# Scores of the two-head tile as raw fp32 products in four quarters of TensorE

**Profiler page.** One profiled execution on the slowest core, in us unless ns is written; L12 is line 12 of the kernel. 1 busy time (PEld: TensorE's weight loads), 2 busy tenths in 40 slices (PEclk: granted clock), 3 DMA queues, 4 the chain that ended last, 5 costly groups with the idle time before them and its releaser, 6 DMA issues.

```text
span 632.1 us, 13002 instructions
## 1 busy us (share of the span) xinstructions
PE 621.8 (98%) x5236; PEld 560.4 (89%) x5236; DVE 439.2 (69%) x878; ACT 314.5 (50%) x595; POOL 245.5 (39%) x202
## 2 busy tenths in 40 slices
PE   7999999999999999999999999999999999999997
PEld 7867767677767789999999999999999999999997
DVE  4788888888888466734433343349999988888886
ACT  3677776777778634212111033345555645445552
POOL 3876877878779479600000026755100000000000
PEclk9999999999999999999999999999999999999999
DMA  6834426334321024400000003321000100001001
GB/s 201 252 105 146 107 84 188 78 114 135 90 81 68 34 101 181 153 2 2 1 0 1 1 29 111 128 114 53 2 1 1 51 1 1 2 1 51 0 2 50
DMA packets 16365, 42.97 MB, mean 68 GB/s; under 512 B 1841, under 2 KB 3377, under 8 KB 16305
## 3 DMA queue, kind: packets, MB, share of 16 engines
q1 hardware_dynamic: 16304, 42.15, 20.7%
HBM read 31.52 MB, written 2.36 MB: 54 GB/s over the span
## 4 chain that ended last, share of the span: by engine, by line
PE 91%; DVE 5%; DMA 1%; issue 1%; POOL 1%; ACT 1%; SPq 0%; DVEq 0%; POOLq 0%; ACTq 0%
PE ps L761 30%; PE ps L790 28%; PE ps L738 13%; PE ps L704 11%; PE ps L720 8%; DVE numer L608 1%; DMA q_first<-in_q_dram 1%; PE ps L668 1%; DVE numer L606 1%; DVE expo L624 1%; DVE denom L621 1%; DVE g_lo L614 1%; DVE numer L627 0%; DVE g_raw L630 0%; DVE x_lo L636 0%
## 5 line engine op out<-in xcount | busy, mean ns | idle before, releaser
L761 PE MATMUL ps<-x_hi,w_st 128*128 128x384 f32 x768 | 213.3, 339 | 0.0
L790 PE MATMUL ps<-g_hi,w_st 128*128 128x384 f32 x768 | 210.6, 335 | 1.8 <-DVE x_lo L636 1.2
L348 POOL TENSOR_TENSOR w_st<-w_raw,w_st 128x512 fp32r<-128x512 f32 x64 | 89.6, 1426 | 141.5 <-ACT w_st L428 141.5
L790 PEld LDWEIGHTS ps<-g_hi,w_st 128*128 128x128 f32 x768 | 140.0, 188 | 2.7 <-issue 1.5
L761 PEld LDWEIGHTS ps<-x_hi,w_st 128*128 128x128 f32 x768 | 140.5, 188 | 0.9 <-issue 0.7
L761 PE MATMUL ps<-x_lo,w_st 128*128 128x384 f32 x384 | 129.9, 338 | 0.0
L790 PE MATMUL ps<-g_lo,w_st 128*128 128x384 f32 x384 | 128.6, 335 | 0.0
L342 POOL TENSOR_SCALAR prob<-prob,recip 128x1152 f32<-128x1152 f32 x72 | 88.6, 1231 | 43.5 <-DVE recip L557 42.6
L539 DVE TENSOR_SCALAR_CACHE_REDUCE prob<-ps 128x1152 f32<-128x1152 f32 x72 | 97.7, 1357 | 8.8 <-PE ps L704 8.3
L587 DVE TENSOR_TENSOR g_raw<-ps,g_raw 128x384 f32<-128x384 f32 x48 | 26.6, 554 | 102.6 <-ACT g_raw L452 102.6
L398 ACT ACTIVATE prob<-prob,negmax 128x1152 f32<-128x1152 f32 x72 | 91.4, 1270 | 5.1 <-DVE prob L539 5.1
(11 more groups left out here) (52 smaller groups left out, 578.6 us busy)
## 6 DMA issues: line engine op xcount, KB each, us to landing
w_raw<-in_w_dram SPq DMA_DIRECT2D x32, 512.0 KB, 3.5
q_st<-q_raw SPq DMA_DIRECT2D x28, 288.0 KB, 5.0
k_raw<-in_k_dram SPq DMA_DIRECT2D x16, 288.0 KB, 3.2
v_all<-in_v_dram SPq DMA_DIRECT2D x16, 288.0 KB, 4.0
q_raw<-in_q_dram SPq DMA_DIRECT2D x7, 576.0 KB, 3.6
out_dram<-y_out SPq DMA_DIRECT2D x12, 192.0 KB, 2.0
q_raw<-in_q_dram SPq DMA_DIRECT2D x2, 288.0 KB, 4.6
q_first<-in_q_dram SPq DMA_DIRECT2D x2, 288.0 KB, 6.3
```

The source lines that it names most:

```text
L348: pool.tensor_tensor(w_slot(1, u % NF, c.start, c.stop), w_raw[:, u % NR, c], w_slot(0, u % NF, c.start, c.stop).bitcast(F32), ALU.subtrac ...
L761: last = pe.matmul(up_bank(u), w_slot(a, ft, kt * P, kt * P + P), (x_hi, x_lo)[b][:, kt, tokens(bk)], start=(kt == 0 and n == 0), stop=(kt ...
L790: last = pe.matmul(down_bank(dt), w_slot(a, ft, DM + dt * P, DM + dt * P + P), (g_hi, g_lo)[b][:, u % NG, :], start=(ft == 0 and n == 0), ...
```

**Timings so far.**

| | us |
|---|---|
| median of 3 runs | 635.29 (635.18 to 635.49) |
| profiled execution's own time | 633.87 |
| its span in the trace | 632.1 |
| TensorE busy | 621.8 (98%) |
| TensorE weight loads busy | 560.4 (89%) |
| VectorE busy | 439.2 (69%) |
| ScalarE busy | 314.5 (50%) |
| GpSimd busy | 245.5 (39%) |
| mean granted TensorE clock | 0.999 of full speed |

**Computes.**

```python
q_pool = q.reshape(B, H, S // 2, 2, D).mean(axis=3)          # 576 queries a head
scores = np.matmul(q_pool, k.transpose(0, 1, 3, 2)) / np.sqrt(D)
attn = softmax(scores)                                       # max, exp, sum + 1e-9
x = np.matmul(attn, v)                                       # to 1152 tokens x 512
h = x @ w_in;  x = np.maximum(0.01 * h, h) @ w_out           # first MLP
h = x @ w_in2; y = (h * np.tanh(softplus(h))) @ w_out2       # second MLP
```

**Modification.** The mixed tile no longer uses the split parts. For each piece of 288 keys it does four fp32 products, each of 64 rows by 64 columns of TensorE: key half by head. Their operands are the raw keys and the unsplit sums of the queries, in a new buffer `q_tail`. That is filled by one copy on VectorE and one on GpSimd for the first pair, and by four small DMAs a pair for the others. The raw keys get two buffers, and their loads wait for the mixed tile's scores of two pairs back. The zero columns of `q_st`, and the memset that made them, are gone.

```diff
-    GAP = D
-    QW = 2 * NQ + GAP
+    QW = 2 * NQ
...
-        k_raw = sb(attn, "k_raw", [P, 2, HK])
+        k_even = sb(attn, "k_even", [P, 2, HK])
...
+        k_raw = (k_even, sb(attn, "k_odd", [P, 2, HK]))
+        q_tail = sb(attn, "q_tail", [P, 2, 2, D])
...
+        TAILS = [slice(NQ - D, NQ), slice(0, D)]
...
             def load_k(n):
                 if n == 1:
-                    sp.wait_ge(k_first_lo, 2)
+                    sp.wait_ge(k_first_hi, 2)
                 else:
-                    sp.wait_ge(k_split, 4 * (n - 1))
+                    sp.wait_ge(scores_ready, PT * (n - 2) + MIXED + 1)
                 for hh in range(2):
-                    sp.dma_start(k_raw[:, hh, :], k[n, hh]).then_inc(k_in[hh], 16)
+                    sp.dma_start(k_raw[n % 2][:, hh, :], k[n, hh]).then_inc(k_in[hh], 16)
...
+                for hh in range(2):
+                    for half in range(2):
+                        sp.dma_start(q_tail[half * D:half * D + D, n % 2, hh, :], q_sum[hh * D:hh * D + D, TAILS[hh]])\
+                            .then_inc(q_tailed, 16)
...
                 pool.tensor_scalar(q_st[:, 0, 0, c], raw[:, 0, :], 1.0, 1.0, ALU.mult, ALU.mult).then_inc(qB_hi, 1)
+                pool.tensor_scalar(q_tail[:, 0, 1, :], raw[:, 0, TAILS[1]], 1.0, 1.0, ALU.mult, ALU.mult)\
+                    .then_inc(q_first_tail, 1)
...
+                else:
+                    pool.wait_ge(q_tailed, 64 * (n - 1))
                 pool.tensor_tensor(q_sum[:, :], q_raw[:, 0, :], q_raw[:, 1, :], ALU.add).then_inc(q_split, 1)
...
-            dve.memset(q_st[:, :, :, NQ:NQ + GAP].bitcast(F32), 0.0).then_inc(zeroed, 1)
...
+            dve.tensor_copy(q_tail[:, 0, 0, :], q_sum[:, TAILS[0]]).then_inc(q_first_tail, 1)
...
+                if tile >= 1:
+                    pe.wait_ge(max_done, tile)
                 if t == MIXED:
-                    heads = [(0, 4 * P), (1, NQ)]
+                    if n == 0:
+                        pe.wait_ge(q_first_tail, 2)
+                    else:
+                        pe.wait_ge(q_tailed, 64 * n)
+                    for piece in range(2):
+                        c = piece * PIECE
+                        for half in range(2):
+                            r = slice(half * D, half * D + D)
+                            for hh in range(2):
+                                last = pe.matmul(ps[hh * D:hh * D + D, 2 * half + piece, 0:PIECE], q_tail[r, n % 2, hh, :],
+                                                 k_raw[n % 2][r, hh, c:c + PIECE], start=True, stop=True)
                 else:
                     part, hh, c = PLACE[t]
-                    heads = [(hh, hh * (NQ + GAP + D) + part * 2 * P + c)]
...
+                    col = hh * (NQ + D) + part * 2 * P + c
...
```

More of the change, by code:

```diff
@@ L101, in attention_two_mlps @@
         g_raw = sb(whole, "g_raw", [P, 3, BLK])
-        consts, zeroed, ident_zero, ident_ready = sem("consts"), sem("zeroed"), sem("ident_zero"), sem("ident_ready")
+        consts, ident_zero, ident_ready = sem("consts"), sem("ident_zero"), sem("ident_ready")
         k_in, q_in, v_in = [sem("k_in0"), sem("k_in1")], sem("q_in"), [sem(f"v_in{j}") for j in range(4)]
@@ L111, in attention_two_mlps @@
         k_split, q_split = sem("k_split"), sem("q_split")
+        q_first_tail, q_tailed = sem("q_first_tail"), sem("q_tailed")
         scores_ready, max_done, exp_done = sem("scores_ready"), sem("max_done"), sem("exp_done")
@@ L212, in _ @@
             qB = q_first[:, :, :]
-            sp.dma_start(k_raw[:, 0, :], k[0, 0]).then_inc(k_in[0], 16)
+            sp.dma_start(k_raw[0][:, 0, :], k[0, 0]).then_inc(k_in[0], 16)
             sp.dma_start(q_raw[0:D, :, :], q[0, 0:D]).then_inc(q_twice[0], 16)
             sp.dma_start(q_raw[D:P, :, :], q[0, 0:D]).then_inc(q_twice[1], 16)
-            sp.dma_start(k_raw[:, 1, :], k[0, 1]).then_inc(k_in[1], 16)
+            sp.dma_start(k_raw[0][:, 1, :], k[0, 1]).then_inc(k_in[1], 16)
             sp.dma_start(qB[0:D], q[0, D:P]).then_inc(q_twice[2], 16)
@@ L245, in move_q @@
                 for hh in range(2):
-                    c = hh * (NQ + GAP)
+                    c = hh * NQ
                     for half in range(2):
@@ L291, in first_pair_B @@
                 raw = q_first[:, :, :]
-                c = slice(NQ + GAP, QW)
+                c = slice(NQ, QW)
                 pool.wait_ge(q_twice[2], 16)
@@ L305, in sum_q @@
                     pool.wait_ge(q_first_lo, 2)
+                    pool.wait_ge(q_first_tail, 2)
+                else:
+                    pool.wait_ge(q_tailed, 64 * (n - 1))
                 pool.tensor_tensor(q_sum[:, :], q_raw[:, 0, :], q_raw[:, 1, :], ALU.add).then_inc(q_split, 1)
@@ L323, in hi_of_k @@
                     pool.wait_ge(scores_ready, PT * (n - 1))
-                pool.tensor_scalar(k_st[:, n % 2, hh, 0, :], k_raw[:, hh, :], 1.0, 1.0, ALU.mult, ALU.mult)\
+                pool.tensor_scalar(k_st[:, n % 2, hh, 0, :], k_raw[n % 2][:, hh, :], 1.0, 1.0, ALU.mult, ALU.mult)\
                     .then_inc(k_split, 1)
@@ L328, in lo_of_k @@
                 pool.wait_ge(k_split, 4 * (n - 1) + 2 * hh + 1)
-                pool.tensor_tensor(k_st[:, n % 2, hh, 1, :], k_raw[:, hh, :], k_st[:, n % 2, hh, 0, :].bitcast(F32),
+                pool.tensor_tensor(k_st[:, n % 2, hh, 1, :], k_raw[n % 2][:, hh, :], k_st[:, n % 2, hh, 0, :].bitcast(F32),
                                    ALU.subtract).then_inc(k_split, 1)
@@ L387, in first_k_hi @@
                 act.wait_ge(k_in[hh], 16)
-                act.copy(k_st[:, 0, hh, 0, :], k_raw[:, hh, :]).then_inc(k_first_hi, 1)
+                act.copy(k_st[:, 0, hh, 0, :], k_raw[0][:, hh, :]).then_inc(k_first_hi, 1)
             def first_q_hi(part):
@@ L421, in split_w_hi @@
                         act.wait_ge(q_moved[j], 16 * (NPAIR - 1))
+                    act.wait_ge(q_tailed, 64 * (NPAIR - 1))
                 elif u < EARLY:
@@ L529, in first_k_lo @@
                 dve.wait_ge(k_first_hi, hh + 1)
-                dve.tensor_tensor(k_st[:, 0, hh, 1, :], k_raw[:, hh, :], k_st[:, 0, hh, 0, :].bitcast(F32), ALU.subtract)\
+                dve.tensor_tensor(k_st[:, 0, hh, 1, :], k_raw[0][:, hh, :], k_st[:, 0, hh, 0, :].bitcast(F32), ALU.subtract)\
                     .then_inc(k_first_lo, 1)
@@ L659, in _ @@
             pe.wait_ge(ident_ready, 1)
-            pe.wait_ge(zeroed, 1)
             for _ in range(36):
@@ L690, in scores @@
                         pe.wait_ge(k_split, 4 * n)
+                if tile >= 1:
+                    pe.wait_ge(max_done, tile)
                 if t == MIXED:
-                    heads = [(0, 4 * P), (1, NQ)]
+                    if n == 0:
[9 more added lines that the diff above has]
+                                                 k_raw[n % 2][r, hh, c:c + PIECE], start=True, stop=True)
                 else:
                     part, hh, c = PLACE[t]
-                    heads = [(hh, hh * (NQ + GAP + D) + part * 2 * P + c)]
[L696 to L705, removed]
+                    col = hh * (NQ + D) + part * 2 * P + c
+                    for piece in range(2):
+                        c = piece * PIECE
+                        for i, (a, b) in enumerate(PARTS):
+                            for half in range(2):
+                                r = slice(half * D, half * D + D)
+                                last = pe.matmul(ps[:, 2 * half + piece, 0:PIECE], q_st[r, n % 2, a, col:col + P],
+                                                 k_st[r, n % 2, hh, b, c:c + PIECE], start=(i == 0), stop=(i == 2))
                 last.then_inc(scores_ready, 1)
```

**Predicted.** The prediction took TensorE to bound the attention stretch where the change acts. From 635.3 us it took 5.2 us saved in the mixed tiles and added 0.2 us lost at the start: 630.3 us, range 629.2 to 632.8.

**After the run.** New time over old: 0.9932, so faster.

| | before | after |
|---|---|---|
| median | 635.23 us (634.26 to 635.49, 4 runs) | 630.18 us (629.45 to 631.08, 4 runs) |
| ratio to before | | 0.9932, 95% interval 0.9917 to 0.9947 |
| span of the profiled execution | 632.1 us | 628.0 us |
| TensorE busy | 621.8 us | 617.9 us |
| TensorE weight loads busy | 560.4 us | 552.2 us |

The change makes the kernel 0.7% faster: by the interval 3.4 to 5.3 us.

The account below looks back on a forecast made before the run.

Parts of the forecast that it names:

- TensorE bounds the attention: Attention stretch: TensorE busy 24.79 of 25.00 us, so the mixed tile's time moves the end, once per pair, eight times.
- the price of the products, taken from the values: Mixed tile's scores: a pair of raw fp32 products costs 0.56 us; with four quarters at once, the tile takes 1.12 us.
- The strongest way to a slower kernel: Mixed tile: quarters' records run only two at a time, eight products cost 2.24 us, end about 639.2 us; chance slower 0.13.
- the saving per tile: Mixed tile's scores on TensorE: 1.77 us falls to 1.12 us, saving 0.65 us a pair, 5.2 us in all.
- the 0.2 us lost at the start: Start: the extra GpSimd copy delays the low part of the second head's first queries, awaited by TensorE; estimated 0.2 us.
- VectorE's row maximum of the mixed tile: Mixed tile: VectorE, free at 121.73, needs 1.36 us for it, over before the next scores at about 123.4.
- the tail transfers: Each pair in the attention: four small transfers of tails have most of a pair's time and stay off TensorE's path.
- the earlier key loads: Each pair in the attention: these loads have most of a pair's time and stay off TensorE's path.

**Why the prediction was right, and which terms were off.**

Right: TensorE bounds the attention, so what the mixed tile takes there moves the end. TensorE is busy 24.80 of 25.00 us after the change too. The tile's step (start of the transposes to start of the values) went from 2.36 to 1.84 us, 0.52 us eight times, 4.2 us. The first product of the MLPs starts at 209.51 instead of 213.70 us, and the span fell from 632.1 to 628.0 us. The medians went from 635.23 to 630.18 us.

Right: the price of the products, taken from the values. The prediction had 8 raw fp32 products, four at a time, at 1.12 us; the tile took 1.13 us, and its records start four at a time. **The main cause of the gain is that four products of 64 rows by 64 columns run at once on TensorE.** With the same raw operands in products of 64 rows by 128 columns, only two at once, the tile took 2.10 us and the kernel 637.71 us, ratio 1.0045 (1.003 to 1.006), slower than before the change. With the old split products and their zero columns put back and all the rest of the change kept it took 635.36 us, ratio 1.0014 (1.0002 to 1.0026). Both ratios are to the kernel before timed beside them, 634.18 us. So neither the raw operands by themselves nor the moved loads bring anything. Split products in four quarters were not run, so how much the raw operands add once there are quarters is open.

The sum behind it: a wave of raw fp32 records over 288 columns costs 0.243 us (doubling the products added 0.97 us for four waves), and a product has two records, 0.49 us of its place on TensorE. A wave of fp32r products costs 0.132 us: the old mixed tile had six pairs more than an ordinary tile and took 0.79 us more (1.77 - 0.98). The old tile needed 12 waves at 0.132 us, the new one 4 at 0.243 us. A raw product is 3.7 times as long as a split one, but replaces three of them, and the zero columns had let each head use only half the width. The Trainium skill's page "FP8 and Floating Point Precision", section "TensorE Precision Notes", says that true fp32 takes four passes through the array. If a split product is taken as one pass, the measured 3.7 is near that. The Trainium skill's page "TensorEngine Tiling (Array Packing)", section "Tiling Modes", counts four independent tiles of 64 x 64 and two of 64 x 128. The four and the two records that start together here agree.

The strongest way to a slower kernel was priced at 639.2 us, if the records of the quarters ran only two at a time. They don't. The kernel with the 64 x 128 products, which do run two at a time, shows about what that would have cost: 637.71 us. The estimate took 0.28 us a wave from the values, with their fixed part in it; a wave alone is 0.243 us.

Off in size: the saving per tile, 0.65 us in the prediction and 0.52 in the trace. The missing term is the handover from the transposes to the mixed tile's scores. It went from 0.59 to 0.71 us, 0.12 us eight times, about 1.0 us. It isn't a wait for data: the trace names none there, products of 64 x 128 under the same waits start after 0.61 us, and it stays 0.71 us with the products doubled. It isn't a slower load of weights either: one of 64 x 64 takes 132 ns, one of 64 x 128 takes 188 ns. The transposes have the form 64 x 128, the old scores too; the new ones are 64 x 64. The Trainium skill's page "TensorEngine Tiling (Array Packing)", section "Tiling Modes", states that changing the tiling mode drains TensorE, while another tile of the same mode does not. By that rule the change adds one drain to each mixed tile. The trace agrees with it: 0.71 us where the form changes behind the transposes, 0.59 to 0.61 us where it stays.

Wrong: the 0.2 us lost at the start, by GpSimd's extra copy ahead of the low part of the second head's first queries, which TensorE awaits. GpSimd's high part and low part before, then high part, copy and low part after:

```profile
11.73 1.05 POOL L297 TENSOR_SCALAR q_st<-q_first 128x576 fp32r<-128x576 f32 x1
12.87 1.40 POOL L299 TENSOR_TENSOR q_st<-q_first,q_st 128x576 fp32r<-128x576 f32 x1
...
11.53 1.05 POOL L307 TENSOR_SCALAR q_st<-q_first 128x576 fp32r<-128x576 f32 x1
12.55 0.24 POOL L308 TENSOR_SCALAR q_tail<-q_first 128x64 f32<-128x64 f32 x1
12.76 1.40 POOL L311 TENSOR_TENSOR q_st<-q_first,q_st 128x576 fp32r<-128x576 f32 x1
```

The copy takes 0.24 us, but it delays the low part by only 0.09 us: from the start of the high part to the start of the low part it is 1.23 us instead of 1.14. And in the profiled execution the first queries of the second head came 0.2 us earlier (GpSimd began on them at 10.02 instead of 10.22 us), so the scores of the third tile began at 14.25 instead of 14.37 us, earlier and not later.

What the sum did not have at all is the clock at the start. In some executions of every kernel here that was timed more than once, the mean granted clock of TensorE over the span reads 0.997 or a little less. The three such executions that were profiled show it at its lower level (1.2 GHz) for about 3 us, soon after the wait for the second head's first queries. The change's two runs with a mean of 1.0 took 629.45 and 629.76 us, its two at 0.997 took 630.60 and 631.08, so the stretch costs about 1 us where it comes. The kernel before has it as well: beside the variants its 28 runs had medians of 634.18 and 634.09 us, 633.46 to 635.26 where the clock held or nearly, and 634.96 to 636.00 in the six at 0.997. A median of four runs moves by some tenths with how many of them have it. The two profiled executions, both without this stretch, took 633.87 and 629.76 us, 4.1 us apart, as the tile says. The medians differ by 5.05 us. The clock probably makes up for the rest, but it isn't shown: three of the four runs behind 635.23 us lie at 635.18 to 635.49, where mostly runs with the stretch lie, and no clock is on record for them. So that the predicted 630.3 us met the measured 630.18 this closely is in part luck: these 0.9 us made up for the 1.0 us that the handovers took from the forecast saving. The interval of the measured difference, 3.4 to 5.3 us, holds the 4.2 us.

The rest held: VectorE's row maximum of the mixed tile is off the path (it ends at 121.15 us, before the next scores at 121.36), and the tail transfers, the second key buffer and the earlier key loads leave no wait on TensorE.

**What to carry to other kernels.**

Where a product uses 64 rows and only half of its 128 columns does useful work, put the two halves in columns of their own and count waves, not products: here raw fp32 in four quarters (4 waves of 0.243 us) beat three split products padded with zeros (12 waves of 0.132 us), and raw fp32 padded with zeros (8 waves) lost to both. Add about 0.12 us for each change of the products' form that the new shape brings in, as measured here behind transposes. Look at the granted clock of single stretches before a difference of 1 us between medians is put down to the code.

**What the runs showed of the hardware that was not expected.**

- The order of products over quarters hardly matters. With both products of a quarter back to back four records still start together, and the tile takes 1.15 us instead of 1.13; records that wait for one quarter do not hold up the ones behind them that go to other quarters.
- A handover between forms costs: 0.71 us from the start of 18 transposes (64 x 128) to products of 64 x 64, 0.59 to 0.61 us to products of 64 x 128. From the last transposes to the MLP's products of 128 x 128 it is 0.71 us as well, in the kernel before (212.99 to 213.70) and after (208.80 to 209.51).
- The clock falls after a short wait at the start, or doesn't. After waits of 0.99, 1.32, 1.38 and 1.64 us ahead of the third tile (TensorE busy for 3.01, 2.68, 2.62 and 2.36 us from 12 to 16 us) it stayed at its upper level. After waits of 1.59, 1.82 and 2.00 us (busy for 2.40, 2.17 and 2.00 us) it fell to the lower one for most of the next 4 us (0.57 to 0.68 granted). The wait of 1.59 us with the fall and that of 1.64 us without it show that the wait alone does not decide. The runs with a mean clock of 0.997 or less are 1 to 2 us longer. Such a mean was seen in 18 of 33 timed runs of the changed kernel and its variants, and in 6 of 28 runs of the kernel before beside the variants. With GpSimd's copy moved out of the wait it was 3 of 6 runs, with the copy in it 15 of 27. Which other part of the moved work makes it more frequent, if any does, is open.
